# Table reads of TensorE in a routed two-layer kernel: one read of the expert per tile, the slot by modulo, the present expert in a register

## What was changed

TensorE no longer reads the slot from the table: it is the expert modulo `RING` (2). The expert of tile p + 1 is read once, at the head of the pass, and kept in the register `pe_expert`; the next pass takes the old slot and piece count from that register, before it reads anew. The two reads that stood between `transpose_y` and `second_product_hi`, and the two behind the loop, are gone. The register is set to 0 ahead of each loop. Other engines and the table are as before.

```diff
+            expert = pe.alloc_register("pe_expert")
             for m in range(2):
                 mo = moes[m]
 
-                def weights(g):
-                    slot = pe.value_load(tab[0:1, m, bass.ds(g + TAB_SLOT, 1)], min_val=0, max_val=1)
-                    return slot, pe.value_load(tab[0:1, m, bass.ds(g + TAB_E, 1)], min_val=0, max_val=E - 1) * RAWS + E * RAWS * m
+                def weights(e):
+                    return pe.snap(e % RING, min_val=0, max_val=RING - 1), e * RAWS + E * RAWS * m
...
                 last = pe.value_load(tab[0:1, m, TAB_LAST:TAB_LAST + 1], min_val=E - 1, max_val=TILES - 2)
+                pe.reg_mov(expert, 0)
                 with pe.Fori(0, last) as p:
-                    slot, pieces = weights(p + 1)
+                    old_slot, old_pieces = weights(pe.snap(expert, min_val=0, max_val=E - 1))
+                    e = pe.value_load(tab[0:1, m, bass.ds(p + TAB_E + 1, 1)], min_val=0, max_val=E - 1)
+                    pe.reg_mov(expert, e)
+                    slot, pieces = weights(e)
                     transpose_h(p)
                     first_product(p + 1, 0, slot, pieces)
                     if m == 0:
                         transpose_y(p + 1)
-                    old_slot, old_pieces = weights(p)
                     second_product_hi(p, old_slot, old_pieces)
                     if m == 0:
                         logits_y(p + 1)
...
                 transpose_h(last)
-                slot, pieces = weights(last)
+                slot, pieces = weights(pe.snap(expert, min_val=0, max_val=E - 1))
```

## The computation

```python
for t in range(S):                       # B, H, S, D = 4, 8, 768, 48
    y[:, :, t] = einsum(r_t, state + u * k_t v_t)
    state = w_t * state + k_t v_t
x = y as [3072, 384]

# layer 1: logits = normalized(x) @ normalized(expert_emb).T / tau
# layer 2: logits = x @ w_gate, and a second gate sigmoid(x @ w_output_gate)[chosen expert]
expert_idx = argmax(logits, axis=1)
gate = softmax(logits)[expert_idx]
for e in range(8):
    mask = expert_idx == e
    h = maximum(x[mask] @ w1[e], 0)      # 384 -> 1024
    out[mask] = gate[mask] * (h @ w2[e]) # 1024 -> 384
```

## The kernel as it stood

| | |
|---|---|
| median of 3 runs | 804.28 us |
| profiled execution | 805.82 us, span 804.1 us |
| granted TensorE clock, mean of the span | 0.978 |
| TensorE matmul busy | 734.2 us (91%) |
| TensorE weight loads busy | 646.0 us (80%) |
| VectorE busy | 503.9 us (63%) |
| ScalarE busy | 390.5 us (49%) |
| GpSimd busy | 161.2 us (20%) |
| matmul busy in 285 to 500 us (first layer) | 211.40 of 215.00 us |
| second product with high parts (L1339) | 880 matmuls, 166.9 us busy |
| first product with high parts (L1313) | 660 matmuls, 176.9 us busy |

### Its profile

How to read it: one execution, slowest core, us unless ns; L and a number is a source line. 1 busy time by engine, 2 the same in 40 slices (tenths; PEclk the granted TensorE clock), 3 DMA queues, 4 the chain that set the end, 5 groups by cost and what they waited for, 6 DMA issues and landing times.

```text
span 804.1 us, 21458 instructions
## 1 busy us (share of the span) xinstructions
PE 734.2 (91%) x5566; PEld 646.0 (80%) x5567; DVE 503.9 (63%) x1363; ACT 390.5 (49%) x761; POOL 161.2 (20%) x202
## 2 busy tenths in 40 slices
PE   3898898883899999999999998799999999999994
PEld 2787776673788889888888887679999999999993
DVE  7889999987557574747575575544544444426621
ACT  3556767871445453636454563154444444425521
POOL 5444655554000000000000000000000000110000
PEclk9989999996999999999999999899999999999998
DMA  6655688634734251413353343233515252415110
GB/s 132 149 149 152 165 244 249 168 105 172 265 99 144 91 194 38 164 47 118 110 196 99 115 132 104 101 119 116 196 35 190 71 166 86 149 43 193 39 34 26
DMA packets 50269, 103.75 MB, mean 129 GB/s; under 512 B 7921, under 2 KB 29904, under 8 KB 50224
## 3 DMA queue, kind: packets, MB, share of 16 engines
q1 hardware_dynamic: 29536, 67.18, 26.9%
q10 hardware_dynamic: 15568, 21.76, 10.1%
q0 software_dynamic: 5120, 14.26, 4.9%
HBM read 85.73 MB, written 19.01 MB: 130 GB/s over the span
## 4 chain that ended last, share of the span: by engine, by line
PE 68%; DVE 11%; issue 7%; DMA 5%; ACT 4%; ACTq 3%; POOL 1%; SPq 1%; DVEq 0%; POOLq 0%
PE bank L1313 18%; PE bank L1339 17%; PE bank L1347 10%; PE bank L1318 9%; PE bank L1328 5%; DMA rk<-rk_in 2%; PE bank L1280 2%; PE bank L1302 2%; DVE Q L760 2%; DVE SF L769 2%; ACT wall L562 2%; PE bank L1129 1%; DMA sorted<-yrow,slot 1%; ACTq L507 1%; POOL rkp L394 1%
## 5 line engine op out<-in xcount | busy, mean ns | idle before, releaser
L1313 PE MATMUL bank<-wall,xT_hi 128*128 (+1 forms) x660 | 176.9, 403 | 1.3 <-ACT xT_hi L655 1.3
L1339 PE MATMUL bank<-wall,hT_hi 128*128 x880 | 166.9, 341 | 0.5 <-ACT hT_hi L664 0.5
L1339 PEld LDWEIGHTS bank<-wall,hT_hi 128*128 128x128 f32 x880 | 154.2, 189 | 7.9 <-issue 5.6
L875 DVE TENSOR_TENSOR wall<-raw,wall 128x1024 f32 (+1 forms) x96 | 111.9, 1220 | 62.2 <-ACT wall L562 58.9
L1313 PEld LDWEIGHTS bank<-wall,xT_hi 128*128 128x128 f32 x660 | 117.5, 188 | 21.1 <-issue 1.8
L659 ACT ACTIVATE hs<-bank 128x512 f32<-128x512 f32 x110 | 65.2, 592 | 106.7 <-PE bank L1318 106.7
L562 ACT ACTIVATE wall<-raw 128x1024 f32 (+1 forms) x96 | 95.1, 1050 | 42.4 <-issue 42.4
L664 ACT ACTIVATE hT_hi<-bank 128x512 fp32r<-128x512 f32 x110 | 59.8, 596 | 70.4 <-PE bank L1328 70.4
L1318 PE MATMUL bank<-wall,xT_lo 128*128 (+1 forms) x330 | 93.9, 392 | 0.0
L1347 PE MATMUL bank<-wall,hT_lo 128*128 x440 | 91.3, 349 | 0.0
L465 POOL DMA_INDIRECT sorted<-yrow,slot x28 | 27.4, 978 | 295.0 <-DVE yrow L1019 295.0
(11 more groups left out here) (198 smaller groups left out, 987.5 us busy)
## 6 DMA issues: line engine op xcount, KB each, us to landing
raw<-wall_in SPq DMA_DIRECT2D x96, 512.0 KB, 4.8
xin<-sorted ACTq DMA_DIRECT2D x59, 194.0 KB, 2.7
rk<-rk_in SPq DMA_DIRECT2D x46, 192.0 KB
v_in<-v_src ACTq DMA_DIRECT2D x24, 192.0 KB, 3.6
vT<-vT_in ACTq DMA_DIRECT2D x48, 96.0 KB, 4.7
wb<-w_in SPq DMA_DIRECT2D x46, 96.0 KB
sorted<-padrow SPq DMA_DIRECT2D x16, 194.0 KB, 2.3
sorted<-yrow,slot POOLq DMA_INDIRECT x28, 2.6
```

Of the source, the lines that this page charges most:

```text
L875: v.tensor_tensor(w_lo[:, slot, cols], raw[:, q], w_hi[:, slot, cols].bitcast(F32), ALU.subtract).then_inc(w_split, 1)
L1313: pe.matmul(bank[n][:, :], xT_hi[:, k, :], w[:, bass.ds(slot, 1), cols].rearrange("p o n -> p (o n)"), start=(k == 0 and w is w_hi), stop= ...
L1339: pe.matmul(bank[2][:, 0:DM], hT_hi[:, j, :], w[:, bass.ds(slot, 1), W2 + j * DM:W2 + (j + 1) * DM].rearrange("p o n -> p (o n)"), start=( ...
```

## Expected

Both routed layers were taken as bound by TensorE. The two reads' 2.7 us plus 0.8 us (stage starts 0.3, shorter head 0.5) made 3.5 us off 804.3: 800.8 us, range 797.0 to 805.0.

## On the chip

Run time stayed within half a per cent, down by 0.38%.

The change takes 800.68 us (median of 17 runs, 796.71 to 803.44), the kernel before 803.92 us in as many runs. The ratio is 0.9962, 95% interval 0.9945 to 0.9979, so about 3.2 us are gone, within 0.5% of the time before. The profiled execution has a span of 799.5 us (before: 804.1).

What follows compares the result with a forecast made beforehand.

Steps and rivals of the forecast that it cites:

- The second layer gives nothing: Second layer: TensorE is busy for 220.00 of 220.00 us, so register work there is hidden; 0 us taken from it.
- The two reads ahead of the second product: First layer, before the second product: removing both reads saves about 0.15 us in each of about 18 tiles, 2.7 us.
- The head is nearly even: Loop head: one read of two goes, about 0.3 us; modulo, register copy and second multiplication come in, nearly balancing it.
- A shorter head: Loop head: a slightly shorter head was to give perhaps 0.5 us more.
- The stage starts: Stage starts, where the sequencer is met by an idle TensorE: a possible gain of 0.3 us.
- The way to the other side: First layer's loop head: slow modulo and copies add 0.3 us in 27 tiles, 8 us less 2.7; 809.6 us; slower: 0.10.

## Afterwards

### Why the prediction was right

The main cause: two table reads stood in TensorE's instruction stream between the transposes of y and the second product of the first layer. With their register operations they held TensorE's sequencer for 1.7 us, and the weight loads of the second product then came 0.16 to 0.25 us late in 22 of 26 passes. Without the two reads the distance from the transposes of y to the second product fell from 11.27 to 6.30 us over 26 passes, and 25 passes of the loop from 278.15 to 275.65 us. With the two reads put back into the changed kernel, their values unused, 25 passes took 279.25 us, and the time, 0.9996 of the kernel before (0.9974 to 1.0018), could no longer be told from it. 800.8 us was forecast, 800.68 us was measured. That the two agree to 0.1 us is luck: the measured ratio alone is uncertain by 1.4 us either way, and the terms for the head and for the stage starts missed by 0.3 and 0.5 us in opposite directions.

- **The second layer gives nothing.** This holds for its loop: TensorE was busy for 220.00 of 220.00 us before and after, and from the first transposes of h to the last it took 258.84 and 258.70 us. But the sequencer's lead there was finite: with the two reads ahead of the second product done twice, the second layer paid 0.66 us a pass. A busy share of 100% says that the present register work is hidden, not how much more would be.
- **The two reads ahead of the second product, 18 tiles at 0.15 us, 2.7 us.** The place, the wait and the net were right; the size before losses was not. The distance shrank by about 0.21 us in each of 24 passes, 4.97 us in all. In the 8 passes that bring a new expert ScalarE's copy of y took it back, as forecast: the logits waited 0.38 us for it in such a pass before and 0.59 us in one after. In the 8 passes right behind them the weight loads of the logits now wait for the same copy, which took back another 0.8 us; this was not forecast. What is left, 2.5 us for 25 passes, also holds what the shorter head of the loop gave, about 0.2 us.
- **Why the reads were late at all.** The forecast named a read's longest time, 578 ns, and drew nothing from it. The wait goes with it: in the 22 passes in which the second of the two reads took 539 to 578 ns, the second product came 0.42 to 0.50 us after the transposes of y, and in the two passes in which it took 305 and 299 ns it came after 0.25 and 0.24 us, as without any read. The lead of the sequencer was just enough for two reads of 0.3 us.
- **The head is nearly even.** The head of the loop is what the sequencer does from the branch to the transposes of h; one read of two goes there. This step was mis-sized. The price of a read was taken from its load, 0.3 us. From one read to the next the sequencer took 0.7 us, as register operations (151 and 46 ns), an assertion (18 ns) and time without a record go with each. The head shrank from 1.9 to about 1.2 us, modulo and copies included. The Trainium skill, Perfetto Trace Analysis, section "Sequencer-only Instruction (DRAIN, etc)", says that for an instruction of the sequencer alone the profiler reports only the execution and leaves out fetch, decode and the push of the semaphore. The records here agree, as those of one read sum to 0.52 us of the 0.7.
- **A shorter head, perhaps 0.5 us.** With the head alone changed the 25 passes fell by 0.23 us, and the time of 12 runs, at a ratio of 0.9990, cannot be told from no change. Its worth lies elsewhere: it pays for the register that carries the expert. With those two reads out, but slot and expert both read and both carried at the head, the head grew by some 0.15 us, lost 2.3 us in 26 passes, and the kernel took 804.98 us against 803.64. With the same carrying moved to the place of the two reads, the 25 passes were 1.89 us shorter than before. So the gain in the loop needs two things: the two reads gone from ahead of the second product, and nothing added at the head, where the sequencer reached the transposes of h just as TensorE did.
- **The stage starts, 0.3 us.** From its first transposes of x to its first of h, the first layer took 7.20 us before and 6.92 after, the second 8.09 and 7.56: 0.8 us. The likely cause of the miss is the same price of a read, which no run isolates: the start of a stage also hangs on a transfer, and it was seen in one trace of each kernel.
- **The way to the other side, slow modulo and copies at 809.6 us.** They are not slow: in one pass of the changed kernel all that follows the one load at the head, from its end at 346.3 us to the transposes' turn at 346.8, fits in 0.5 us. The danger at the head was real all the same. With the two reads moved there from ahead of the second product, the kernel took 846.28 us, the first layer's head growing by 32.1 us in 26 passes.

The Trainium skill, Perfetto Trace Analysis, section "Sequencer Loop", says that a sequencer reads the next instruction, pushes it into a queue if it is one for the engine, and starts to execute it itself if it is a control instruction. The traces agree: in the changed kernel the sequencer is at the first matmul of the second product at 349.7 us, and its weights start to load at 351.33 us.

What stays open: the times alone do not separate the changed kernel from the one that reads slot and expert at the head and carries both at the place of the two reads (0.9983 of the time before, 0.9963 to 1.0003). That the two differ rests on the timelines, 275.65 against 276.26 us for 25 passes, one trace each. Why the second of the two reads took 539 to 578 ns in 22 of 26 passes, where no read at the head or in the second layer took over 330, was not tried, nor was a kernel that keeps one read there. With the reads put back into the changed kernel the distances from the transposes of y to the second product added up to 12.90 us over 26 passes, and not to 11.27 as before; that difference is open too.

### What to carry to other kernels

In this kernel a table read in TensorE's stream cost nothing while the sequencer was ahead, and about its full price once the lead was used up. Find the lead at the place in question by comparing the sequencer's records with the start of the next weight loads, and look for "issue" ahead of weight loads even where the matmuls seem busy without a gap. Price a read from the start of one to the start of the next, not by its load, and look at the longest loads, not at the median. When a read is replaced by a carried register, handle the register where the sequencer has lead, and subtract what the next wait on the path will take back, in the passes behind as well.

### What the runs showed of the hardware

- Two table reads more in a pass of the first layer, once there was no lead left, cost 1.3 us a pass ahead of the second product and 1.44 us at the head of the loop (medians).
- The second of the two reads ahead of the second product took 539 to 578 ns in 22 of 26 passes of the first layer; with all four reads of a pass at the head none took over 320 ns. In the kernel before, no read in the second layer took over 320 ns.
- At the end of the first layer, behind a wait of TensorE of 2.0 us, the granted clock was 0.50, that is 1.2 of 2.4 GHz, from 496.0 to 501.7 us after the change; the like stretch before (500.0 to 505.3 us) had a mean of 0.74. This tile is therefore left out of the 25 passes. Window of that stretch after the change (us, busy of the engines, clock, DMA share, GB/s):

```profile
496.00:501.70 5.70, 5.70 (x21) 5.39 (x21) 1.22 (x8) 0.86 (x4) 0.00 (x0) 0.50 0.00 0
```
